# Second denominators summed on GpSimd, its work confined to VectorE's PSUM phase, and VectorE's SBUF steps put in one block

## The diff under test

The second denominator of each step is summed by GpSimd instead of VectorE. The GpSimd work of a step (up to four mixing operations, then the accumulating transfer for the first pair, then the sum for the second) waits for VectorE's quotient of pair `p - 3`. VectorE runs Newton product, reciprocal and quotient of pair `p - 2` after the numerators rather than before them, and those of pair `p - 3` together right after the first gate product of the next step. The second products trail by four halves of a unit more, and ScalarE's copy of a finished output chunk goes from behind the hidden terms of one step to ahead of those of the next.

```diff
-B_LAG = 16
+B_LAG = 20
@@ scalar: rsqrt
                     act.wait_ge(s_added, 16 * (q + 1))
                     act.wait_ge(s_q, q + 1)
                 else:
-                    act.wait_ge(s_late_q, 2 * q + 2 - LATE_PAIR)
+                    act.wait_ge(s_q, 2 * q + 2 - LATE_PAIR // 2)
@@ scalar: steps
                 if k % 4 == 3 and k // 4 + 1 not in TURNED:
                     x_high(k // 4 + 1)
+                if k % 4 == 3:
+                    z_copy((k - 11) // 4)
                 hidden(p)
                 hidden(p + 1)
                 if k % 4 == 2:
                     if k // 4 + 1 in TURNED:
                         x_high(k // 4 + 1)
-                    z_copy((k - 10) // 4)
@@ vector: steps
                 gated(m)
+                newton_product(p - 3)
+                reciprocal(p - 3)
                 if k % 4 == 1 and k // 4 - 1 in TURNED:
                     y_low(k // 4 - 1)
-                newton_product(p - 3)
-                if k % 4 == 1:
-                    gated(m + 1)
-                    reciprocal(p - 3)
-                else:
-                    reciprocal(p - 3)
-                    gated(m + 1)
+                if k % 4 == 3 and k // 4 + 1 in TURNED:
+                    x_low(k // 4 + 1)
+                quotient(p - 3)
+                gated(m + 1)
                 if k % 4 == 0:
                     y_turn(k // 4 - 1)
-                quotient(p - 3)
+                gated(m + 2)
+                if k % 4 == 0 and k // 4 - 1 not in TURNED:
+                    y_low(k // 4 - 1)
                 if k % 4 == 1:
                     for step in range(2, 6):
                         soft(k // 4 + 2, step)
@@
                 if k % 4 == 3:
-                    if k // 4 + 1 in TURNED:
+                    if k // 4 + 1 not in TURNED:
                         x_low(k // 4 + 1)
                     soft(k // 4 + 3, 1)
-                gated(m + 2)
-                if k % 4 == 0 and k // 4 - 1 not in TURNED:
-                    y_low(k // 4 - 1)
-                if k % 4 == 3 and k // 4 + 1 not in TURNED:
-                    x_low(k // 4 + 1)
+                numerators(p)
+                numerators(p + 1)
                 newton_product(p - 2)
                 reciprocal(p - 2)
                 quotient(p - 2)
-                numerators(p)
-                numerators(p + 1)
-                add_square(p + 1)
@@ gpsimd
+            def sum_of(p):
+                if not 0 <= p < N2 // 2:
+                    return
+                pool.wait_ge(s_abs, 2 * p + 2)
+                nc.gpsimd.tensor_tensor(den(2 * p, 2), den(2 * p, 2), sqr(2 * p, 2), ALU.add).then_inc(s_q, 1)
+
-            for k in range(4 * EARLY - 5, TAIL_AT + 1):
+            for k in range(4 * EARLY - 5, TAIL_AT):
                 c, part = divmod(k + 5, 4)
                 p = 2 * (k - OFF2)
+                wait(pool, s_g, p - 2)
                 for step in range(4):
-                    if step == 3:
-                        add_square(p)
                     if c < NCH and 4 * part + step < MIXES:
                         mix(pool, c, 4 * part + step)
+                add_square(p)
+                sum_of(p + 1)
             for p in range(LATE_PAIR, N2 // 2):
-                pool.wait_ge(s_abs, 2 * p + 2)
-                nc.gpsimd.tensor_tensor(den(2 * p, 2), den(2 * p, 2), sqr(2 * p, 2), ALU.add).then_inc(s_late_q, 1)
+                sum_of(p)
```

More of the change, by code:

```diff
@@ L275, in moe_kernel @@
         s_t3 = sem("cubic_ready")
-        s_late_q = sem("late_denominator_ready")
         s_added = sem("square_added")
-        s_q = sem("odd_denominator_ready")
+        s_q = sem("denominator_ready")
         s_inverse = sem("inverse_root_of_beta_ready")
@@ L1088, in numerators @@
                     cubic(n)
[L1090 to L1094, removed]
             def newton_product(p):
```

## What the kernel has to compute

```python
def _moe_ref(x, w_gate, w_val, w_out):
    gate = 1.0 / (1.0 + np.exp(-(x @ w_gate)))
    val = x @ w_val
    return (gate * val @ w_out).astype(np.float32)

def _moe2_ref(x, w_in, w_out, a, b):
    h = x @ w_in
    h2 = h * h
    h3 = h2 * h
    P = a[0] + a[1] * h + a[2] * h2 + a[3] * h3
    Q = 1.0 + np.abs(b[0]) * np.abs(h) + np.abs(b[1]) * h2
    g = P / (Q + 1e-06)
    return (g @ w_out).astype(np.float32)

x = _attn_ref(x, weight_gen)    # softmax over 7 taps, weighted sum of the 7 last tokens
x = _moe_ref(x, ...)
return _moe2_ref(x, ...)
```

## Where the time went without the edit

| | before |
|---|---|
| median of 3 runs | 1477.73 us |
| the profiled execution | 1476.17 us |
| its span | 1474.0 us |
| PE busy | 1332.9 us (90%) |
| DVE busy | 1233.4 us (84%) |
| ACT busy | 1105.6 us (75%) |
| POOL busy | 432.0 us (29%) |
| chain that ended last | DVE 32%, PE 31%, ACT 19%, issue 13%, DMA 4% |

### One profiled run, no edit

How to read it: one execution, slowest core, us unless ns; L and a number is a source line. 1 busy time by engine, 2 the same in 40 slices (tenths; PEclk the granted TensorE clock), 3 DMA queues, 4 the chain that set the end, 5 groups by cost and what they waited for, 6 DMA issues and landing times.

```text
span 1474.0 us, 31624 instructions
## 1 busy us (share of the span) xinstructions
PE 1332.9 (90%) x13368; PEld 1163.1 (79%) x13368; DVE 1233.4 (84%) x1460; ACT 1105.6 (75%) x1445; POOL 432.0 (29%) x277
## 2 busy tenths in 40 slices
PE   6898999899989989998999999899989989998877
PEld 5677788788878778887878788798878878887765
DVE  7666888898978889888889888888988888878785
ACT  4376778777868778886877878687787868878755
POOL 0434341432323243241434324143432412100011
PEclk9999999999999999999999999999999999999977
DMA  8121322223232132323213232311322232122110
GB/s 225 38 49 26 90 44 51 66 49 89 47 95 55 26 85 54 85 51 91 47 29 94 54 81 55 88 47 31 94 54 78 55 86 48 23 49 47 40 22 17
DMA packets 56654, 90.51 MB, mean 61 GB/s; under 512 B 5952, under 2 KB 37058, under 8 KB 56512
## 3 DMA queue, kind: packets, MB, share of 16 engines
q1 hardware_dynamic: 46576, 55.75, 13.1%
q0 software_dynamic: 9792, 32.51, 11.8%
q10 hardware_dynamic: 144, 0.23, 0.1%
HBM read 37.87 MB, written 16.52 MB: 37 GB/s over the span
## 4 chain that ended last, share of the span: by engine, by line
DVE 32%; PE 31%; ACT 19%; issue 13%; DMA 4%; SPq 1%; POOL 1%; ACTq 0%; DVEq 0%; POOLq 0%
PE acc L538 13%; DVE work L1116 7%; PE ring L480 6%; PE ring L463 6%; ACT work L775 5%; DVE work L1080 5%; PE ring L468 5%; DVE work L1076 4%; DVE work L1107 4%; DVE work L1094 3%; ACT work L757 3%; ACT work L749 3%; ACT work L756 3%; DVE work L1100 3%; DVE u L1071 2%
## 5 line engine op out<-in xcount | busy, mean ns | idle before, releaser
L538 PE MATMUL acc<-out_w,work 64*128 64x192 f32 x4096 | 419.6, 334 | 42.6 <-ACT zsb L805 30.8
L538 PEld LDWEIGHTS acc<-out_w,work 64*128 64x128 f32 x4096 | 359.4, 193 | 76.7 <-ACT zsb L805 37.2
L538 PE MATMUL acc<-out_w,u 64*128 64x192 f32 x3072 | 309.2, 325 | 1.2
L1243 POOL DMA_DIRECT2D work<-work x64 | 57.2, 893 | 812.2 <-ACT work L757 797.0
L1071 DVE TENSOR_TENSOR u<-ring,u 128x512 f32<-128x512 f32 (+1 forms) x204 | 133.9, 656 | 178.9 <-ACT u L743 175.7
L538 PEld LDWEIGHTS acc<-out_w,u 64*128 64x128 f32 x3072 | 264.7, 188 | 21.1 <-PE acc L538 5.1
L756 ACT ACTIVATE work<-ring,coef 128x512 f32<-128x512 f32 (+1 forms) x272 | 184.8, 679 | 120.2 <-PE ring L484 103.5
L743 ACT ACTIVATE u<-ring 128x512 f32<-128x512 f32 (+1 forms) x204 | 116.4, 570 | 166.8 <-PE ring L484 165.9
L749 ACT ACTIVATE work<-ring,coef 128x512 f32<-128x512 f32 (+1 forms) x272 | 212.7, 782 | 0.0
L463 PE MATMUL ring<-xt,gate_w 64*128 64x512 f32 (+1 forms) x612 | 183.6, 406 | 29.2 <-DVE work L1080 25.9
L1116 DVE SCALAR_TENSOR_TENSOR work<-work,coef 128x1024 f32<-128x1024 f32 (+1 forms) x136 | 204.9, 1507 | 2.8
(11 more groups left out here) (104 smaller groups left out, 2812.3 us busy)
## 6 DMA issues: line engine op xcount, KB each, us to landing
work<-work POOLq DMA_DIRECT2D x60, 512.0 KB, 5.0
window<-in_x_dram SPq DMA_DIRECT2D x14, 960.0 KB, 7.7
out_dram<-zsb SPq DMA_DIRECT2D x15, 384.0 KB, 3.8
x_turned<-blocks SPq DMA_DIRECT2D x52, 96.0 KB, 2.0
y_turned<-y_stage SPq DMA_DIRECT2D x52, 96.0 KB, 2.0
xt<-x_turned SPq DMA_DIRECT2D x13, 256.0 KB, 2.9
xt<-x_turned SPq DMA_DIRECT2D x26, 128.0 KB, 4.4
yt<-y_turned SPq DMA_DIRECT2D x13, 256.0 KB, 2.9
```

The lines of the kernel that those rows point to most:

```text
L538: last = nc.tensor.matmul(dst, src[rows, b * P:(b + 1) * P], w[rows, i, :], start=i == 0 and half == 0 and n == 0, stop=i == last_i and ha ...
```

## Forecast, written ahead of the run

Bound by a chain of waits mostly through VectorE: 21.3 us a step against 21.6, so 20 us less over 64 steps, about 6 more back, 3 lost at the end; 1478 becomes about 1462, predicted 1463 us, range 1432 to 1496.

## On the chip

Run time went up by 1.7%.

The changed kernel is slower: 1500.13 us (median of 4 runs, 1498.58 to 1502.94) against 1474.98 us for the kernel before on the same chip; ratio 1.0172, 95% interval 1.0133 to 1.0210. The profiled execution has a span of 1497.9 us against 1474.0 us.

What follows compares the result with a forecast made beforehand.

Steps and rivals of the forecast that it cites:

- The loop of a step: New loop per step: six SBUF steps 7.4, gate products 1.4, TensorE 3.1, ScalarE readings 7.3, last numerator operations 1.4; together 20.6 us.
- That is 21.3 us against 21.6: Step time where the change acts: 20.6 us plus 0.7 for splits of x and y, against 21.6 before.
- The 21.6 us of before: Step time of the kernel before, from 37 denominator sums in 800 us.
- 20 and 6 off: Savings: 64 steps x 0.3 = 20 us, and about 6 us more in steps that were disturbed twice.
- allowing for rests that overlap: Allowance, given no size of its own, in going from 1478 us before to about 1462 us.
- The 3 us for later outputs at the end: At the kernel's end, the later outputs were to cost 3 us.
- The relief of VectorE: On VectorE: the sum, 1.46 us a step, leaves; keeping GpSimd from its SBUF steps returns about 45 us of 800.
- The output copy: Copy comes earlier against the second product, removing most of 18.4 us of TensorE's waiting in 800 us.
- The way named to the other side: GpSimd's 2.6 us sum runs into VectorE's SBUF block: 0.7 us more a step, 1500 us; slower by over 1%: chance 0.25.

## Afterwards

### Why the prediction was wrong

The forecast was 1463 us, faster; the time was 1500.13 us, slower by 1.7%, outside the range of 1432 to 1496 us. The main cause of the slowdown is the serial stretch on VectorE. With the change, six SBUF steps (two each of Newton product, reciprocal and quotient: the block) stand between the last numerator of a step and the second gate product, which TensorE needs for its next bank: 8.9 us in a plain step, 9.96 with a split of x or y in it, against 7.2 us in a plain step of the kernel before. TensorE waits for it in every step, 60.9 us of 800 against 23.0 before. Moving that one gate product ahead of one SBUF step (1.28 us), with all else as changed, took the time from 1500.1 to 1429.6 us.

- **The loop of a step.** The prediction added up the new loop, from the numerators through the block, TensorE and ScalarE's twelve readings back to the numerators, and put it at 20.6 us without the splits. The plain step measured 20.9 us. From 761.70 to 782.63 us the terms were 7.5 us for the six SBUF steps (forecast 7.4), 1.4 for two gate products (1.4), 3.1 for TensorE (3.1), 7.4 for the twelve readings (7.3) and 1.5 for the last numerator (1.4). The shape of the new loop was right.
- **The step that failed: "That is 21.3 us against 21.6".** The mean step was 22.2 us. The splits were put at 0.7 us a step and measured 1.1 us in every second step, 0.55. Put at nothing was TensorE's clock: after the waits of 2.24 us that the block with a split causes, it ran at 1.2 GHz for some 3 us, 1.7 us of work lost in each of 16 of 17 such steps by the granted clock. These took 23.4 to 23.6 us, and the one whose clock stayed up took 22.0; that is 0.8 us a step. 20.9 + 0.55 + 0.8 makes 22.25, against 22.16 measured. The loop was counted with TensorE at full clock, although the same count said that it would wait.
- **A clean loop set against a mean.** The 21.6 us of before was a mean over steps from 19.4 to 26.3 us that held disturbances, the output copy's wait among them. The new loop was estimated without any. Compared kind with kind, the plain steps grew from 19.7 to 20.9 us on average (the least disturbed of before took 19.4), and the steps with a split stayed as they were, 23.6 and 23.5 us: what the relief took from them, the longer stretch and the clock put back, as far as the means tell it; the parts were not isolated.
- **The terms around the loop.** From 1478 us the prediction took 20 and 6 off and put 3 on, which makes 1455, and gave 1462 "allowing for rests that overlap"; no run shows these 7 us by themselves. The 3 us for later outputs at the end have the wrong sign: from the last numerator to the end of the span it took 12.1 us, against 15.5 before, and 12.1 with the later outputs alone.
- **The relief of VectorE.** It came as forecast, and more: 108 us less busy over the span. It was off the path: VectorE now stands 174.3 us of 800 waiting for ScalarE's linear terms, and is then busy without a gap where TensorE waits.
- **The output copy.** Right: the later outputs alone take the kernel from 1470.56 to 1451.03 us. The change contains this saving and is slower all the same.
- **The way named to the other side.** The prediction named as its rival that GpSimd's sum runs into the block and adds 0.7 us a step, for 1500 us. That time was met, but by chance: the sum added 0.25 us (the first Newton product, at whose start it was still running, took 1.39 us, the second 1.14), and what filled up the time was the clock. The sum moved to GpSimd, without the block and the gate, saved time (1451.03 to 1438.70 us).

GpSimd's gate, its wait for VectorE's quotient, is what the block rests on: without it the changed kernel took 1745.85 us. Yet the block is not undone by putting three steps back ahead of the numerators: with the gate where it is, this took 1491.26 us, as those steps then run beside GpSimd and TensorE waits for the last numerator instead (63.8 us of 800).

In the steady stretch 0.55 us in each of 64 steps would be 35 us, and the time rose by 25. The ends show the difference: the changed kernel was 6.4 us ahead at the end of the 17th step (407.77 against 414.14 us), 27.3 us behind at the last numerator (1485.8 against 1458.5), and 3.4 us shorter after it. What put it ahead at the start was not isolated.

### What to carry to other kernels

When steps of an engine are gathered in one block to keep another engine off them, ask what waits for the first operation behind the block: put that operation inside, as early as its inputs allow, and keep in the block only what must be there. Compare a new loop step for step with the old one (plain step with plain step), never an ideal sum with a mean; and where the sum leaves TensorE waiting, price its clock as well. Time taken off an engine that then idles elsewhere is no gain: look for the serial stretch, not for the busy share.

### What the runs showed of the hardware

TensorE's clock fell not during the wait but about a microsecond after its end: a wait of 2.24 us to 792.64 us, a granted clock of 0.89 to 794 and 0.61 to 798. Another wait as long (2.23 us, to 705.23) was followed by the full clock, and the waits of 1.07 and 1.15 us kept it too. With three SBUF steps put back ahead of the numerators, even a wait of 3.10 us (to 504.7) was followed by 1.00 up to 512 us. So the length of the wait alone doesn't settle it. Two VectorE splits of 0.64 us each took 3.61 us beside GpSimd's mixing, while the numerators, which read PSUM and SBUF, took 0.69 and 0.75 us beside it or alone.
